# Copying the turned probabilities of a unit whole, by one engine at a time

### Which function is being tuned?

```python
B, H, S, D = 2, 8, 768, 64
mask = q_assign[:, :, :, None] == k_assign[:, :, None, :]   # same cluster
scores = scale * np.matmul(q, k.transpose(0, 1, 3, 2))
scores = np.where(mask, scores, -1e9)
scores = scores - np.max(scores, axis=-1, keepdims=True)
attn = np.exp(scores)
attn = attn / (np.sum(attn, axis=-1, keepdims=True) + 1e-09)
out = np.matmul(attn, v)
```

### Which lines change?

Before, ScalarE copied the first three blocks of every unit out of `misc` and VectorE the last three, each after the three transposes that it needed. Now all six blocks of an even unit are copied by ScalarE and all six of an odd unit by VectorE, in one instruction that reads both banks, after all six transposes. TensorE waits once before the six transposes of a unit, for the one copy of the unit before.

```diff
+        def turned_tiles():
+            return misc[:, :, 0:HALF].rearrange("p g (c q) -> p g c q", c=3)
+
+        def turned_into(u):
+            j = u % IN_GROUP
+            return probT[u // IN_GROUP % 2][j % 2][:, :, cols(j // 2)].rearrange("p (g c) q -> p g c q", g=2)
...
-            def copy_left(u):
+            def copy_even(u):
                 k, j = u // IN_GROUP, u % IN_GROUP
-                act.wait_ge(turned, 2 * u + 1)
+                act.wait_ge(turned, 2 * u + 2)
                 wait_past(act, pv_done, T * (k - 1))
-                act.activation(probT[k % 2][j % 2][:, 0:3, cols(j // 2)],
-                               misc[:, 0, 0:HALF].rearrange("p (c q) -> p c q", c=3), ACT.Copy).then_inc(left_copied, 1)
+                act.activation(turned_into(u), turned_tiles(), ACT.Copy).then_inc(even_copied, 1)
...
                 for w in (u, u + 1):
-                    if 0 <= w - TURN_LAG < ALL_UNITS:
-                        copy_left(w - TURN_LAG)
+                    if 0 <= w - TURN_LAG < ALL_UNITS and w % 2 == 0:
+                        copy_even(w - TURN_LAG)
                     if w < ALL_UNITS:
                         exps(w)
...
             def turn(u):
                 pe.wait_ge(prob_ready, u + 1)
-                for g, copied in enumerate((left_copied, right_copied)):
-                    wait_past(pe, copied, u)
+                wait_past(pe, (odd_copied, even_copied)[u % 2], (u + 1) // 2)
+                for g in range(2):
                     for j in range(3):
                         mm = pe.transpose(misc[:, g, cols(j)], prob[u % KEPT][:, cols(3 * g + j)], ident[:, :])
                     mm.then_inc(turned, 1)
...
                 if j == 0:
-                    pe.wait_ge(left_copied, IN_GROUP * (k + 1))
-                    pe.wait_ge(right_copied, IN_GROUP * (k + 1))
+                    pe.wait_ge(even_copied, IN_GROUP // 2 * (k + 1))
+                    pe.wait_ge(odd_copied, IN_GROUP // 2 * (k + 1))
...
-            def copy_right(u):
-                k, j = u // IN_GROUP, u % IN_GROUP
+            def copy_odd(u):
+                k = u // IN_GROUP
                 eng.wait_ge(turned, 2 * u + 2)
                 wait_past(eng, pv_done, T * (k - 1))
-                eng.tensor_copy(probT[k % 2][j % 2][:, 3:6, cols(j // 2)],
-                                misc[:, 1, 0:HALF].rearrange("p (c q) -> p c q", c=3)).then_inc(right_copied, 1)
+                eng.tensor_copy(turned_into(u), turned_tiles()).then_inc(odd_copied, 1)
...
                     if w < ALL_UNITS:
                         cap_scores(w)
-                    if 0 <= w - TURN_LAG < ALL_UNITS:
-                        copy_right(w - TURN_LAG)
+                    if 0 <= w - TURN_LAG < ALL_UNITS and w % 2 == 1:
+                        copy_odd(w - TURN_LAG)
```

More of the change, by code:

```diff
@@ L253, in build @@
         turned = sem("turned")
-        left_copied = sem("left_copied")
-        right_copied = sem("right_copied")
+        even_copied = sem("even_copied")
+        odd_copied = sem("odd_copied")
         pv_done = sem("pv_done")
```

### What did one profiled run look like?

One profiled execution on the slowest core, in us unless ns is written; L12 is line 12 of the kernel. 1 busy time (PEld: TensorE's weight loads), 2 busy tenths in 40 slices (PEclk: granted clock), 3 DMA queues, 4 the chain that ended last, 5 costly groups with the idle time before them and its releaser, 6 DMA issues.

```text
span 583.4 us, 9931 instructions
## 1 busy us (share of the span) xinstructions
PE 537.7 (92%) x3312; PEld 412.2 (71%) x3313; DVE 353.8 (61%) x651; ACT 271.9 (47%) x480; POOL 130.7 (22%) x133
## 2 busy tenths in 40 slices
PE   3489999999999999989999991999999999999995
PEld 0386777776767677745554431999999999999994
DVE  5475868686868686639973500465555656665552
ACT  2366767676767676744315110333333444333330
POOL 2906262727272710000000260001000000000100
PEclk9999999999999999999999995899999999999998
DMA  8725050505050105008910096015464183736641
GB/s 331 226 87 190 27 190 29 190 27 190 29 190 29 28 29 172 2 15 290 319 45 1 20 323 200 19 36 191 162 219 142 39 295 131 244 144 209 215 156 33
DMA packets 34427, 78.96 MB, mean 135 GB/s; under 512 B 4787, under 2 KB 6871, under 8 KB 34392
## 3 DMA queue, kind: packets, MB, share of 16 engines
q1 hardware_dynamic: 29560, 67.48, 34.6%
q0 software_dynamic: 2240, 6.31, 2.9%
q10 hardware_dynamic: 2592, 4.74, 2.5%
HBM read 63.52 MB, written 12.88 MB: 131 GB/s over the span
## 4 chain that ended last, share of the span: by engine, by line
PE 88%; DMA 4%; DVE 3%; issue 2%; ACT 2%; POOL 0%; SPq 0%; ACTq 0%; POOLq 0%; DVEq 0%
PE sq L931 20%; PE pv L792 12%; PE misc L774 11%; PE pv L943 5%; PE pv L944 5%; PE pv L948 5%; PE sq L863 4%; PE sq L850 4%; PE st L850 4%; PE st L863 3%; PE sq L765 3%; PE sq L766 3%; PE st L765 3%; PE st L766 3%; PE misc L921 1%
## 5 line engine op out<-in xcount | busy, mean ns | idle before, releaser
L931 PEld LDWEIGHTS sq<-rowsT,w_sb 128*128 128x128 f32 x1024 | 119.3, 195 | 2.6 <-DVE rowsT L1195 1.3
L931 PE MATMUL sq<-rowsT,w_sb 128*128 128x128 f32 x1024 | 119.6, 279 | 0.9 <-DVE rowsT L1195 0.9
L592 ACT ACTIVATE prob<-prob,row_min 128x768 f32<-128x768 f32 x96 | 89.3, 930 | 10.9 <-DVE prob L1038 10.6
L774 PEld LDWEIGHTS misc<-ident,prob 128*128 128x128 f32 x576 | 65.3, 141 | 28.3 <-ACT prob L592 15.5
L774 PE MATMUL misc<-ident,prob 128*128 128x128 f32 x576 | 81.0, 276 | 2.2 <-ACT probT L584 1.4
L1045 DVE COPY probT<-misc 128x384 f32<-128x384 f32 x96 | 53.4, 556 | 45.6 <-PE misc L774 45.6
L692 ACT ACTIVATE hidden_hi<-sq 128x512 fp32r<-128x512 f32 x32 | 19.1, 597 | 130.9 <-PE sq L931 130.9
L1121 DVE TENSOR_TENSOR w_lo<-w_in,w_hi 128x1024 fp32r<-128x1024 f32 x64 | 74.2, 1220 | 4.0 <-ACT w_hi L661 3.8
L792 PE MATMUL pv<-probT,v_tok 128*64 128x384 f32 x384 | 72.3, 497 | 3.9 <-ACT lg_tok L571 2.3
L584 ACT ACTIVATE probT<-misc 128x384 f32<-128x384 f32 x96 | 46.9, 489 | 58.7 <-PE misc L774 58.7
L661 ACT ACTIVATE w_hi<-w_in 128x1024 fp32r<-128x1024 f32 x64 | 62.6, 1048 | 12.8 <-DMA w_in<-in_w 6.5
(11 more groups left out here) (164 smaller groups left out, 753.4 us busy)
## 6 DMA issues: line engine op xcount, KB each, us to landing
w_in<-in_w SPq DMA_DIRECT2D x32, 512.0 KB, 4.6
w_sb<-in_w SPq DMA_DIRECT2D x32, 512.0 KB, 3.8
qk<-in_qkT SPq DMA_DIRECT2D x8, 768.0 KB, 4.8
qq<-in_qqT SPq DMA_DIRECT2D x8, 768.0 KB, 5.9
kk<-in_kkT SPq DMA_DIRECT2D x8, 768.0 KB, 7.5
scattered<-blank SPq DMA_DIRECT2D x21, 257.0 KB, 6.7
rows_in<-scattered ACTq DMA_DIRECT2D x18, 257.0 KB, 3.7
v_tok<-in_v SPq DMA_DIRECT2D x16, 192.0 KB, 2.5
```

The costliest lines, as they stand in the source:

```text
L592: act.activation(p[:, :], p[:, :], ACT.Exp, scale=-1.0, bias=row_min[:, u % KEPT_MIN:u % KEPT_MIN + 1], accum_out=sums[k % 2][:, j:j + 1]) ...
L774: mm = pe.transpose(misc[:, g, cols(j)], prob[u % KEPT][:, cols(3 * g + j)], ident[:, :])
L931: mm = pe.matmul(banks[f // 4][:, (f % 4) * P:(f % 4 + 1) * P], w1_sb[r][:, c, f * P:(f + 1) * P], rowsT[:, c, :], start=(c == 0), stop=(c ...
```

### How long did it take before?

| | |
|---|---|
| measured time, median (range) | 589.19 us (584.72 to 591.79) |
| profiled execution | 585.17 us |
| its span in the profile | 583.4 us |
| TensorE busy | 537.7 us (92%) |
| VectorE busy | 353.8 us (61%) |
| ScalarE busy | 271.9 us (47%) |
| GpSimd busy | 130.7 us (22%) |
| TensorE's share of the chain that ended last | 88% |
| of it the transposes of the probabilities (L774) | 11% |
| of it the products with the values (L792) | 12% |
| half copies by VectorE (L1045) | 96, mean 556 ns |
| half copies by ScalarE (L584) | 96, mean 489 ns |

### Did it help?

The kernel now needs 0.55% more time.

The change makes the kernel slower by half a per cent: 589.39 us (median of 20 runs) against 585.54 us for the kernel before in the same comparison, a ratio of 1.0055 with a 95% interval of 1.0038 to 1.0073. The three runs shown ahead of the prediction had scattered from 584.72 to 591.79 us, so their median of 589.19 us lay above that of twenty runs. The profiled spans are 583.4 us before and 587.3 us after.

What follows compares the result with a forecast made beforehand. The prediction took TensorE to set the pace, so shorter copies on VectorE and ScalarE save nothing. Later release in 16 gaps adds 0 to 2.4 us, giving 590 us, range 583 to 596.

Steps and rivals of the forecast that it cites:

- Within 1%, at most 2.4 us slower: Whole kernel: 590 us predicted, chance 0.72 of staying within 1%; faster by over 1% 0.1, slower by over 1% 0.18.
- a sum of 0 to 2.4 us: Gaps after odd units, two in six pairs, 16 in all, lose 0 to 0.15 us each through later release.
- TensorE sets the pace, and shorter work on the other engines shortens nothing: From 100 to 140 us TensorE is busy 39.41 of 40 us, VectorE 28.61, ScalarE 28.58; their savings shorten nothing.
- The whole copies take about 0.95 and 0.93 us: Per pair of units, VectorE goes from 1.11 to about 0.95 us and ScalarE from 0.98 to about 0.93.
- In the gap without other TensorE work the whole copy just fits: After an odd unit with only scores between: VectorE's copy would end at 154.04, the next weight load began at 154.14.
- the strongest way that I named to the other side: Late whole copies make transposes wait 0.2 us in most of 48 pairs: about 599 us; slower by over 1%, 0.18.
- the spare times: Before the next transposes: 0.4 us spare after an even unit with two value products between; after an odd unit, just fits.

### Why was the prediction right, and where its sum was short?

The measured outcome is 0.55% slower (589.39 against 585.54 us in the medians, ratio of the means 1.0055, 1.0038 to 1.0073), or 3.86 us in the two traces. The attention runs in eight steps of twelve units (six pairs); the pipeline fills in the first and empties in the last. Two causes share the loss about evenly, and both were shown by taking them away. In the six middle steps VectorE's whole copy (0.96 us) stands ahead of its inversion of the row sums; ScalarE waits for the inverse, so that its next work, the copy of the one-hot codes out of a PSUM bank that the products with the values need, is late, and TensorE's products wait 0.43 us for that, once a step: 1.91 us. In the first and the last step a whole copy stands bare between two sets of transposes, or ahead of the last products: 0.97 + 0.78 + 0.40 = 2.15 us.

**"Within 1%, at most 2.4 us slower": held, but the sum was short.** I had predicted 590 us with a range of 583 to 596 and a sum of 0 to 2.4 us. The absolute number came so near 589.39 partly because the 589.19 us that it started from was high; with the 585.54 us of the comparison, the loss was 3.85 us in the medians and 3.86 us in the traces, beyond the end of the sum. By the interval of the ratio it is 2.2 to 4.3 us, whose lower end still touches it.

**"TensorE sets the pace, and shorter work on the other engines shortens nothing": right.** VectorE's busy time fell by 6.2 us and ScalarE's by 5.4 us, and the kernel got slower.

**"The whole copies take about 0.95 and 0.93 us": right for VectorE, high for ScalarE.** They took 958 and 808 ns. Each engine makes one copy per pair of units in place of two (I wrote "per unit" once, but the sum goes by pairs). Two half copies were 2 x 556 and 2 x 489 ns, so one instruction less per pair saves 154 ns on VectorE and 170 ns on ScalarE. I had priced ScalarE's copy by its exponential of the same size, which took 928 ns in the same trace; why that takes longer isn't shown. The Trainium skill, "VectorE: DVE Perf Modes", in its section on the TRN2 errata, gives 120 cycles at 0.96 GHz and 172 cycles at 1.2 GHz as the fixed part of an instruction from PSUM to SBUF on VectorE and ScalarE, which makes an estimate of 125 and 143 ns; these traces agree in kind, and their 154 and 170 ns lie some 30 ns above it.

**"In the gap without other TensorE work the whole copy just fits": right.** I had counted 16 gaps, two in each step, in which only scores stand between the transposes of an odd and of the next even unit, at 0 to 0.15 us each. In the middle steps the two pairs with such a gap keep their periods of 4.32 and 4.65 us, so the gaps lost nothing there: in one of them VectorE's copy ended at 155.90 us of the span, and the next weight load began at 156.01, the last scores having started at 155.97. Nor did the strongest way that I named to the other side come about, a wait of 0.2 us in most of the 48 pairs: in a middle step only the fourth pair got longer.

**The steps that failed.** The first: I asked of each whole copy only who waits for its data. The inversion needs nothing of it and waits all the same, because it is next in VectorE's order; it began 0.88 us behind the copy's start in place of 0.48. ScalarE's order carries the delay on: it stood 0.74 us idle ahead of its widening of the inverse, with the one-hot copy behind it. The Trainium skill says so of these queues ("PSUM — Partial Sum Buffer", Engine vs sequencer instructions): those of ScalarE and VectorE are strict first in, first out. The trace agrees, with the 0.88 and the 0.74 us. With the inversion put ahead of the copy, and the change otherwise whole, the pair of units with the one-hot copy, the fourth of a step, fell from 5.15 us (4.82 before the change) to 4.65 us, the middle steps by 3.00 us, and the time from 589.39 to 586.49 us, 0.95 us above the median of the kernel before (ratio 0.9999, 0.9968 to 1.0029). The pair fell below its 4.82 us because the one-hot copy was already a little late in the kernel before: there the products started 0.92 us after the transposes ahead of them, 0.14 us behind the end of the one-hot copy, and now they start after 0.74 us.

The second: I read the spare times, 0.4 us behind an even unit and next to none behind an odd one, off one stretch of the middle. Where the pipeline fills, no value products stand between the transposes of an even and an odd unit: TensorE waits 0.99 us for ScalarE there, three times, against 0.34 us before. The first step is 0.97 us longer and not three times 0.65, mostly because its one wait for VectorE's half copy, 0.86 us, is gone. Where it drains, no scores stand between an odd and an even unit: it waits 1.14 us for VectorE, against 0.34 us before. In one run with ScalarE's whole copies alone, only the first step of the attention was longer, by 0.84 us; in one with VectorE's alone, the middle steps were longer by 1.96 us, the last by 0.78 and the stretch behind it by 0.40 (the first step of that run can't be read, as its clock fell to half). With half copies in the first and the last step, whole ones in the middle and the inversion ahead, the kernel took 583.88 us (ratio 0.9965, 0.9934 to 0.9996), the first and the last step as long as before the change.

At the drain two engines that copy half each thus release the tile 0.8 us earlier than one that copies it whole. The Trainium skill says the same of such cases ("Perfetto Trace Analysis", Optimizing Scalar/DVE Operations): where ScalarE or VectorE isn't saturated but causes bubbles on another engine, instructions broken up may let work end sooner. Here they were busy 59% and 45% of the span after the change, and the trace agrees.

### What carries over to other kernels?

When an instruction on an engine with idle time gets longer, look not only for who waits for its result but for what stands behind it in that engine's order, and follow that through the next engine's order to the one that sets the pace; a small, ready piece of work is cheaply put ahead of a long copy. Merging two short copies saved 154 and 170 ns a pair here, which shortened nothing, as neither engine set the pace; it delays the release, which cost time wherever nothing covered it. Look at the fill and the drain of a pipeline by themselves: the slack read in the middle of this one wasn't there.

### What did the runs show of the hardware that I had not expected?

With odd units copied whole by VectorE and even units half by each engine, TensorE waited 1.19 us for a copy in the first step, where it had waited 0.86 us before the change; it was busy 2.47 of the 4 us from 32 to 36 us (2.80 before the change), and soon after, its granted clock fell from 1.00 to 0.50, that is from 2.4 to 1.2 GHz. The 32 small matmuls that came then took 6.12 us in place of 3.68, and the pair of units that holds them 11.87 us in place of 7.91. That run took 594.92 us, 5.5 us more than with the whole change, though it does only a part of it. One run shows the drop, and it was not repeated. The kernel before, whose copies are all half ones, had a lower mean granted clock too in five of the 23 runs that were measured beside the experiments, 0.974 to 0.979 against 0.982 to 0.985, and took 589.26 to 591.45 us in them; here the mean was 0.974. So the drop need not come from the way the copies are made, and what sets it off stays open.
